# Expert rows fetched as four 32-partition pieces and turned by VectorE's block transpose instead of TensorE

## The edit

Each tile is gathered by four indirect DMAs. x_rows is seen as 12288 rows of 128 elements; piece i takes from partition p the token of lane 32i + p%32 and the segment p//32 of its row, and lands in 128 columns of the buffer. One VectorE block transpose (32x32 blocks) of the whole tile then writes the turned tile into PSUM. The rows of w1 are put in the matching order on the host. The indices for the pieces are made once for all tiles by one more matmul with a 0/4 matrix (spread) and one addition, and likewise for the two early tiles. TensorE's turn_rows is gone; TensorE waits for the next tile's rows before the last quarter of up(i), and VectorE turns them after the first half of up(i) is done.

```diff
@@ GpSimd
+            x_segs = x_rows.rearrange("n (s e) -> (n s) e", s=SEGS)
+            def gather_segs(buf, rows, places):
+                for i in range(SEGS):
+                    pool.indirect_dma_start(out=xg[:, buf, i * P:(i + 1) * P], out_offset=None, in_=rows,
+                                            in_offset=bass.IndirectOffsetOnAxis(ap=places[i], axis=0)).then_inc(
+                        xg_in[buf], DMA_INC)
             def gather_early(tile):
-                pool.indirect_dma_start(out=xg[:, tile, :], out_offset=None, in_=x_rows[0:EARLY * P, :],
-                                        in_offset=bass.IndirectOffsetOnAxis(ap=token_of_early[:, tile:tile + 1], axis=0)
-                                        ).then_inc(xg_in[tile], DMA_INC)
+                gather_segs(tile, x_segs[0:EARLY * P * SEGS, :], [segs_early[:, tile, i:i + 1] for i in range(SEGS)])
...
-                    hold(early_token_ready, 1)
+                    hold(early_token_ready, 2)
                     for tile in range(EARLY_TILES):
                         gather_early(tile)
...
-            pool.wait_ge(token_ready, 1)
+            pool.wait_ge(token_ready, 2)
...
             def gather_slots(tile, buf):
-                nc.gpsimd.tensor_copy(slot_idx[:, buf:buf + 1], token_of_slot[:, bass.ds(tile, 1)]).then_inc(slot_idx_ready, 1)
-                hold(slot_idx_ready, tile + (1 - EARLY_TILES))
-                pool.indirect_dma_start(out=xg[:, buf, :], out_offset=None, in_=x_rows,
-                                        in_offset=bass.IndirectOffsetOnAxis(ap=slot_idx[:, buf:buf + 1], axis=0)).then_inc(
-                    xg_in[buf], DMA_INC)
+                nc.gpsimd.tensor_copy(slot_idx[:, buf, :], tile_idx[:, bass.ds(tile, 1), :]).then_inc(slot_idx_ready, 1)
+                hold(slot_idx_ready, tile + (1 - XG_BUFS))
+                gather_segs(buf, x_segs, [slot_idx[:, buf, i:i + 1] for i in range(SEGS)])
...
             for k in range(EARLY_TILES, XG_BUFS):
-                gather_slots(k, k)
+                gather_segs(k, x_segs, [tile_idx[:, k, i:i + 1] for i in range(SEGS)])
@@ VectorE
+            def x_turn(k, buf):
+                if isinstance(k, int) and k <= FIRST_LOOPED:
+                    dve.wait_ge(xg_in[k], SEGS * DMA_INC)
+                else:
+                    dve.wait_ge(hid_done, HALVES * k - 1)
+                nc.vector.transpose(ps_gT.rearrange("p c (s j) -> p c s j", j=SQ),
+                                    xg[:, buf, :].rearrange("p (s c i) -> p c s i", s=SEGS, c=DC)).then_inc(gT_done, 1)
+            def segs_of_early():
+                dve.wait_ge(early_token_done, 2)
+                dve.wait_ge(part_done, EARLY_PARTS + 1)
+                tt(segs_early[:, :, :], ps_e_segs[:, :, 0:EARLY_TILES].rearrange("p s t -> p t s"),
+                   c_("segment").unsqueeze(2).to_broadcast([P, EARLY_TILES, SEGS]), ALU.add).then_inc(early_token_ready, 1)
...
             dve.wait_ge(token_done, 1)
+            in_parts(token_parts, ps_token)
             nc.vector.tensor_copy(token_of_slot[:, :], ps_token).then_inc(token_ready, 1)
+            dve.wait_ge(token_ready, 1)
+            nc.vector.tensor_copy(tile_idx[:, :, SEGS:], token_of_slot[:, :].unsqueeze(2))
+            dve.wait_ge(token_done, 2)
+            tt(tile_idx[:, :, 0:SEGS], ps_segs.rearrange("p s t -> p t s"),
+               c_("segment").unsqueeze(2).to_broadcast([P, TILE_COLS, SEGS]), ALU.add).then_inc(token_ready, 1)
...
-            def expert_step(i, head, gates=None):
+            def expert_step(i, head, buf, gates=None):
+                x_turn(i + 1, buf)
                 x_lo(i + 1)
                 hidden_lo(i)
                 take_y(i - 1, head, gates=gates)
@@ TensorE
-            def turn_rows(buf, k, landed):
-                pe.wait_ge(xg_in[buf], landed)
-                wait(pe, gT_split, k)
-                for d in range(DC):
-                    last = turn(ps_gT[:, d, :], xg[:, buf, d * P:(d + 1) * P], identity)
-                last.then_inc(gT_done, 1)
+            def spread(dst, parts):
+                pe.wait_ge(tables_in, DMA_INC)
+                return mm(dst, c_("spread"), parts[:, :, :], start=True, stop=True)
...
-            def up(k, rank, at_slot, fine):
+            def up(k, rank, at_slot, fine, next_rows=None):
...
+                    if d == DC - 1 and next_rows is not None:
+                        buf, landed = next_rows
+                        pe.wait_ge(xg_in[buf], landed)
...
-            down(0, 0, at_slot, 1, ps_y_of[0], False)
+            down(0, 0, at_slot, 1, ps_y_of[0], False, (0, 1))
+            pe.wait_ge(token_ready, 1)
+            spread(ps_segs, token_parts).then_inc(token_done, 1)
+            down(0, 0, at_slot, 1, ps_y_of[0], False, (2, 3))
...
-                up(i, rank, pe.snap(slot_at(rank)), False)
-                turn_rows(buf, i + 1, landed)
+                up(i, rank, pe.snap(slot_at(rank)), False, (buf, landed))
@@ host
-        "w1": moe_w1,
+        "w1": moe_w1.reshape(NE, SEGS, DC, SQ, FE).swapaxes(1, 2).reshape(NE, DM, FE),
```

More of the change, by code:

```diff
@@ L129 @@
 EARLY_GATHER_AT = 16
+SQ = 32
+SEGS = P // SQ
+INDICES = SEGS + 1
+EARLY_PARTS = EARLY // TRIPLE + 2
+assert DM == SEGS * P and DC == SEGS
 EARLY_MARK = 8
@@ L170, in constant_table @@
         "token": p[:, None] + P * np.arange(TILES)[None, :],
+        "spread": SEGS * (p[:, None] % SQ == p[None, :] % SQ),
+        "segment": (p // SQ)[:, None],
+        "in_segment": p[:, None] // SQ == np.arange(SEGS)[None, :],
         "same_expert": rows(np.tile(np.arange(TILES) > 0, NE)),
@@ L217, in build @@
         token_of_slot = keep("token_of_slot", [P, TILE_COLS], I32)
-        slot_idx = keep("slot_idx", [P, XG_BUFS], I32)
+        tile_idx = keep("tile_idx", [P, TILE_COLS, INDICES], I32)
+        slot_idx = keep("slot_idx", [P, XG_BUFS, INDICES], I32)
         token_of_early = keep("token_of_early", [P, EARLY_COLS], I32)
+        segs_early = keep("segs_early", [P, EARLY_TILES, SEGS], I32)
         steer_early = keep("steer_early", [P, 1], I32)
@@ L353, in build @@
         e_waste = r("e_waste", [P, TILES], F32)
+        e_parts = r("e_parts", [P, SEGS, EARLY_COLS], F32)
+        token_parts = r("token_parts", [P, SEGS, TILE_COLS], F32)
         r = Region(w_at, W_SLOT * 4)
@@ L397, in build @@
                                             for i, n in enumerate((NE, EARLY, EARLY_COLS)))
+        ps_e_segs = banks[6][:, TRIPLE * P + 48:TRIPLE * P + 48 + SEGS * EARLY_COLS].rearrange("p (s t) -> p s t", s=SEGS)
+        ps_segs = banks[7][:, TILES * NE + TILE_COLS:TILES * NE + (1 + SEGS) * TILE_COLS].rearrange("p (s t) -> p s t", s=SEGS)
         ps_gT, ps_hid, ps_hT, ps_y = quad(0), [banks[1], banks[2]], [quad(3), quad(4)], banks[5]
@@ L685, in next_gate @@
                 earlier = (buf - 1) % XG_BUFS
-                gather_gate(earlier, slot_idx[:, earlier:earlier + 1], gate_in)
+                gather_gate(earlier, slot_idx[:, earlier, SEGS:], gate_in)
             def split_next(k):
@@ L859, in x_hi @@
                 act.wait_ge(gT_done, k + 1)
+                if isinstance(k, int):
+                    wait(act, hid_done, HALVES * k)
                 copy(xT_hi[:, :, :], ps_gT).then_inc(gT_hi, 1)
@@ L1147, in _, with in_parts @@
             over_early = lambda a: a.unsqueeze(2).to_broadcast([P, EARLY, NE])
+            def in_parts(parts, tokens):
+                n = tokens.shape[-1]
+                tt(parts[:, :, :], tokens.unsqueeze(1).to_broadcast([P, SEGS, n]),
+                   c_("in_segment").unsqueeze(2).to_broadcast([P, SEGS, n]), ALU.mult)
+            def x_turn(k, buf):
[5 more added lines that the diff above has]
+                                    xg[:, buf, :].rearrange("p (s c i) -> p c s i", s=SEGS, c=DC)).then_inc(gT_done, 1)
             def x_lo(k):
@@ L1240, in list_early @@
                 dve.wait_ge(early_token_done, 1)
+                in_parts(e_parts, ps_e_token)
                 nc.vector.tensor_copy(token_of_early[:, :], ps_e_token).then_inc(early_token_ready, 1)
+            def segs_of_early():
[3 more added lines that the diff above has]
+                   c_("segment").unsqueeze(2).to_broadcast([P, EARLY_TILES, SEGS]), ALU.add).then_inc(early_token_ready, 1)
             dve.wait_ge(decay_in, DMA_INC)
@@ L1260, in _ @@
                 if t % TRIPLE == 0 and t > 0:
+                    if t // TRIPLE - 1 == EARLY_PARTS:
+                        segs_of_early()
                     copy_parts(t // TRIPLE - 1)
@@ L1279, in _ @@
                     list_early()
+            dve.wait_ge(kT_copied, TILES)
+            x_turn(0, 0)
             x_lo(0)
@@ L1311, in _ @@
             nc.vector.reciprocal(gate[:, :], r_sum[:, :]).then_inc(gate_ready, 1)
+            x_turn(1, 1)
             dve.wait_ge(count_done, 1)
@@ L1402, in _ @@
             dve.wait_ge(steer_ready, 1)
+            x_turn(2, 2)
             x_lo(2)
@@ L1445, in _ @@
```

(29 more changed lines are left out.)

## The program it belongs to

```python
def _attn_ref(q, k, v):                       # (4, 8, 768, 64)
    for t in range(S):
        state = gamma[None, :, None, None] * state + np.einsum('bhd,bhe->bhde', k[:, :, t], v[:, :, t])
        y[:, :, t] = scale * np.einsum('bhd,bhde->bhe', q[:, :, t], state)

def _moe_ref(x, modality_id, w_gate, modality_bias, w1, w2):   # x (3072, 512), w1 (8, 512, 1024)
    logits = x @ w_gate + modality_bias[modality_id]
    e_idx = np.argmax(logits, axis=1)
    gate_w = softmax(logits)[np.arange(N), e_idx]
    for e in range(E):
        mask = e_idx == e
        h = np.maximum(x[mask] @ w1[e], 0.0)
        out[mask] = gate_w[mask, None] * (h @ w2[e])

def _moe2_ref(x, w_in, w_out):                # w_in (512, 2048)
    h = x @ w_in
    return (h * (1.0 / (1.0 + np.exp(-1.702 * h)))) @ w_out
```

## Baseline

| what | value |
|---|---|
| time, median of 3 | 965.92 us |
| profiled execution: its own time, its span | 965.33 us, 963.8 us |
| TensorE matmul busy | 946.2 us (98%) |
| VectorE busy | 485.7 us (50%) |
| ScalarE busy | 410.1 us (43%) |
| GpSimd busy | 247.9 us (26%) |
| chain that ended last | PE 94%, DMA 2%, issue 1%, DVE 1%, ACT 1% |

### Profiler output for the unedited kernel

The page is one execution under the profiler, slowest core; times in us unless marked ns, Lnnn a source line. Parts: engine busy times, 40 slices in busy tenths (PEclk is TensorE's granted clock), DMA queues, the critical chain, the costliest instruction groups (busy, mean ns, idle before and its releaser), DMA issues.

```text
span 963.8 us, 16746 instructions
## 1 busy us (share of the span) xinstructions
PE 946.2 (98%) x5941; PEld 776.0 (81%) x5942; DVE 485.7 (50%) x759; ACT 410.1 (43%) x657; POOL 247.9 (26%) x279
## 2 busy tenths in 40 slices
PE   7999999999999999999999999999999999999997
PEld 5878877888888888887788888888888888888886
DVE  2487684222222222234756875456687545766453
ACT  1435522222222222233666654356665435564442
POOL 3435426655334765200220001032000200000001
PEclk7999999999999999999999999999999999999999
DMA  7788496656335656211442334464123445222342
GB/s 256 244 288 315 188 196 190 238 197 210 118 125 171 202 193 249 65 47 68 161 157 66 88 89 152 142 208 131 68 86 90 152 142 164 89 87 88 100 133 74
DMA packets 51721, 145.19 MB, mean 151 GB/s; under 512 B 6204, under 2 KB 6372, under 8 KB 47540
## 3 DMA queue, kind: packets, MB, share of 16 engines
q1 hardware_dynamic: 30160, 85.50, 27.8%
q0 software_dynamic: 11504, 40.74, 12.8%
q10 hardware_dynamic: 9972, 17.89, 5.3%
HBM read 100.81 MB, written 34.90 MB: 141 GB/s over the span
## 4 chain that ended last, share of the span: by engine, by line
PE 94%; DMA 2%; issue 1%; DVE 1%; ACT 1%; POOL 0%; SPq 0%; POOLq 0%; ACTq 0%; DVEq 0%
PE bank L1738 27%; PE bank L1740 26%; PE bank L1739 26%; PE bank L1622 2%; PE bank L1777 2%; PE bank L1648 2%; DMA qk_in<-qk 2%; PE bank L1657 1%; PE bank L1600 1%; PE bank L1638 1%; PE bank L1609 1%; PE bank L1863 1%; PE bank L1668 1%; PE bank L1682 1%; PE bank L1689 0%
## 5 line engine op out<-in xcount | busy, mean ns | idle before, releaser
L1740 PE MATMUL bank<-w_hi,act_lo 128*128 128x512 f32 x384 | 150.3, 391 | 0.0
L1738 PE MATMUL bank<-w_hi,act_hi 128*128 128x512 f32 x384 | 150.1, 391 | 0.0
L1739 PE MATMUL bank<-comb_lo,act_hi 128*128 128x512 f32 x384 | 150.0, 391 | 0.0
L1738 PE MATMUL bank<-mix_hi,w_hi 128*128 128x512 f32 x336 | 131.8, 392 | 1.8 <-ACT h_sum L835 0.8
L1740 PE MATMUL bank<-mix_hi,comb_lo 128*128 128x512 f32 x336 | 131.6, 392 | 0.0
L1739 PE MATMUL bank<-mix_lo,w_hi 128*128 128x512 f32 x336 | 131.0, 390 | 0.0
L835 ACT ACTIVATE w_hi<-comb 128x1024 fp32r<-128x1024 f32 x96 | 96.0, 1002 | 75.9 <-PE bank L1740 73.2
L784 POOL DMA_INDIRECT out<-f_out,token_idx x24 | 26.1, 1088 | 385.7 <-ACT f_out L835 303.0
L1497 DVE TENSOR_TENSOR comb_lo<-comb,w_hi 128x1024 fp32r<-128x1024 f32 x48 | 58.7, 1224 | 72.5 <-ACT w_hi L835 71.8
L1162 DVE TENSOR_TENSOR hT_lo<-bank,hT_hi 128x512 fp32r<-128x512 f32 x52 | 35.8, 691 | 117.8 <-ACT hT_hi L835 117.8
L1503 DVE TENSOR_TENSOR h_sum<-bank,h_sum 128x512 f32<-128x512 f32 x72 | 49.5, 689 | 78.9 <-PE bank L1740 78.7
(11 more groups left out here) (238 smaller groups left out, 1642.1 us busy)
## 6 DMA issues: line engine op xcount, KB each, us to landing
comb<-w_comb SPq DMA_DIRECT2D x24, 1024.0 KB, 5.1
comb<-w_out SPq DMA_DIRECT2D x48, 512.0 KB, 3.6
qk_in<-qk SPq DMA_DIRECT2D x24, 512.0 KB, 5.0
raw<-w SPq DMA_DIRECT2D x24, 512.0 KB, 6.3
weights<-raw POOLq DMA_DIRECT2D x16, 512.0 KB, 4.1
w_comb<-mix_in POOLq DMA_DIRECT2D x8, 1024.0 KB, 4.3
y_slots<-y_out ACTq DMA_DIRECT2D x26, 256.5 KB, 4.3
v_in<-v SPq DMA_DIRECT2D x24, 256.0 KB, 5.6
```

The costliest lines, as they stand in the source:

```text
L1738: mm(dst, hi, w_hi, start=first, stop=False, skip_group_check=skip)
L1739: mm(dst, hi, w_lo, start=False, stop=False, skip_group_check=skip)
L1740: return mm(dst, lo, w_hi, start=False, stop=last, skip_group_check=skip)
```

## Timing with the edit

New time over old: 1.0314, so slower.

The changed kernel took 995.59 us (median of 6 runs, 993.35 to 998.46) against 965.74 us for the kernel before: ratio 1.0314, 95% interval 1.029 to 1.0338. It is 30 us slower. The profiled execution took 995.55 us, with a span of 994.0 us.

What follows compares the result with a forecast made beforehand. TensorE was taken to bound the expert tiles. The terms 965.9 - 12 + 6 + 4.5 + 19 + 5 + 14 gave 1002 us, taken as 1000 us since lateness often overlaps existing waits; range 972 to 1018 us.

Steps and rivals of the forecast that it cites:

- A gather's price does not depend on its size: On GpSimd: a row gather holds it about 1 us whatever its size; 4 bytes cost the same as 2 KB rows.
- 12 us saved: Expert tiles: removing TensorE's turns of 27 tiles, each adding 0.44 us to the chain, saves about 12 us.
- The average of 11 busy us in 50: Expert tiles, windows from 200 to 400 us: VectorE, busy 11 of 50 us, has room for the block transposes.
- Early pair of tiles: Attention: pair issued some 3 us later, ends near 97 us; chunk 17's scaled q comes late, 6 us lost.
- Tile 2: Further indices cost 1.5 us and three more gathers 3.8; its copy of indices goes; 4.5 us lost.
- Tile 8: Gathers for tiles 2 to 7 push the second expert's split 23 us; rows land at 236, wanted at 217: 19 lost.
- Tile 19: GpSimd regains too little before the third expert's split, a 31 us block; the tile waits 5 us more.
- Tile 23: Its gather, behind the eight-step mixing and the first y rows, comes 14 us late.
- The way to a faster kernel that was named: If 512-byte gathers hold GpSimd a quarter as long, every wait vanishes: 954 us; chance of faster by over 0.3%: 0.12.

## Looking back

### Why the prediction was right, and where its sum was off

The forecast was slower, 1000 us in a range of 972 to 1018; measured 995.6 us, 30 us slower. Its main cause was the right one: the three more indirect gathers for each tile. Each holds GpSimd about 0.95 us, 1.25 us from one start to the next, and at three places (chunk 17 of attention, tile 8, tile 23) TensorE has to wait 6.3, 13.1 and 8.6 us for what stands behind them. With one gather a tile and the turn left on VectorE the kernel took 961.9 us; with four gathers a tile and the turn left on TensorE 989.6 us. Below, up(i) is TensorE's product of tile i with w1, and its start in the two profiled executions shows how late the changed kernel is.

- A gather's price does not depend on its size. This step carried the sum and held: three more gathers of 4 bytes a tile on the kernel before took 990.4 us, four of 512 bytes in place of one of 2 KB 989.6.
- "12 us saved": the turn is worth what was read, 11.85 us a tile instead of 12.33. But VectorE does not have room everywhere. The average of 11 busy us in 50 was read from the middle of the stage; the first turns stand among VectorE's routing work and a weight split. With one gather a tile and VectorE's turns, up(3) still started 5.1 us later than before, and the whole gain was 3.4 us. Of those 5.1 us some 1.6 are the clock: behind a wait of 1.7 us the granted clock was 0.76 for 5 us. This step of the prediction failed: a share of an engine over one stage was taken for all stages.
- Early pair of tiles, gathered during attention, 6 us expected: the wait was 6.3 us, but up(0) came 10.8 us late. The slower clock behind the pause (chunk 17 ran at a granted clock near 0.5) is worth about 2.2 us, as the trace of a kernel with matmuls put into the pause shows, and tile 0's turn in VectorE's queue 1.3 us, as the kernel with one gather a tile shows. The prediction had no term for either. The remaining 1 us is not assigned.
- Tile 2, 4.5 us expected, 3.8 of them for three more gathers: 3.5 us between up(0) and up(3). The amount was near by luck, for the gathers were not its cause: the kernel with one gather a tile lost 3.8 us in the same stretch, and the changed kernel with only tiles 2 to 7 gathered whole 3.1 us. What is left as a cause is the turn on VectorE with the further indices; the two were not told apart.
- Tile 8, whose rows GpSimd gathers behind the block that splits the second expert's weights, 19 us expected: the wait was 13.1 us, and up(8) fell back by 14.3. The rows landed at 240.8 us instead of the forecast 236, but TensorE itself was late by more than was assumed and wanted them at 227.7, not at 217. The mechanism was shown by taking it away: with tiles 2 to 7 gathered whole, the wait went and the kernel took 977.1 us.
- Tile 19, 5 us expected: nothing; the trace has no wait of TensorE between 250 and 400 us. Its last piece was issued at 365.5 us, before TensorE needed it. That TensorE's stops at tile 8 and in attention had given GpSimd that time is likely and was not tested.
- Tile 23, whose gather stands behind a mixing of weights and the first y rows, 14 us expected: a wait of 8.6 us, and up(23) fell back by 11.3. Its first piece went out at 422.4 us instead of 383.8.
- The sum of the terms, 1002 us, was near partly by luck, because its errors had both signs: the terms for tiles 8, 19 and 23 were set 12 us too long, while the slower clock behind pauses and the first turns on VectorE were left out.
- The way to a faster kernel that was named, a gather of a quarter of the bytes in a quarter of the time, does not exist here: a gather holds GpSimd 0.95 us on average with 4 bytes a partition and 0.96 us with 512.

That the idea is sound where GpSimd and VectorE have time was shown by a mixture: with tiles 0 to 5 gathered whole and turned by TensorE, and only later ones in pieces by VectorE, and with GpSimd's loops unrolled and tile 23 gathered earlier, the kernel took 958.4 us, ratio 0.9924 to the kernel before. With no tile turned by VectorE the same code took 969.3 us.

### What to carry to other kernels

Count the instructions that a change adds to an engine with a fixed order of work, and follow them to what stands behind them: 18 more gathers between 155 and 191 us cost 13 us at 228 us, through a block of weights that TensorE did not need before tile 13, at 309 us. An engine that is 26% busy can still be late where its blocks stand; judge its room stretch by stretch, and for a new instruction in a queue look at what is ahead of it there. Where a change pays in one stage and costs in another, apply it only to the tiles where it pays.

### What the runs showed of the hardware

- Indirect gathers of 128 rows hold GpSimd 0.95, 0.96 and 0.99 us on average with rows of 4, 512 and 2048 bytes, and start 1.25 us apart when those of 4 or 512 bytes are issued back to back.
- A pause is followed by work at the lower clock: behind 13.1, 8.6 and 6.3 us without matmuls, windows of 3 us show a granted clock of 0.50 to 0.53. Short waits differ: one of 1.8 us was followed by 0.76 over 7 us in one run, one of 1.7 us by 0.76 over 5 us in another, while one of 1.9 us in a third left the clock at 1.00.
- VectorE's 32x32 block transpose of 128x512 float32 from SBUF to PSUM takes 0.73 us with runs of 32 elements and 1.12 us with every fourth element; TensorE's load of a stationary chunk takes 139 ns contiguous and 208 ns with every fourth element.
